# Attention values with v stationary and the result turned through memory

### What is the reference?

```python
# attention: n_global = 8, n_local = 96
scores = scale * (q @ k.T) - slopes * dist         # masked outside the window and the global keys
a = np.exp(scores - scores.max(-1)); a = a / (a.sum(-1) + 1e-9)
x = a @ v                                          # heads side by side: (2, 768, 512)
# first MLP, 512 -> 2048 -> 512
mu, var = x.mean(-1), x.var(-1)
x = x + np.maximum((x - mu) / np.sqrt(var + 1e-6) * g_ln @ w_ch1, 0) @ w_ch2
# second block: over tokens 768 -> 256 -> 768, then over channels 512 -> 1536 -> 512
u = x + (np.maximum(x.T @ w_tok1, 0) @ w_tok2).T
out = u + np.maximum(u @ w_ch1, 0) @ w_ch2
```

### What was edited?

For tiles 4 to 11 the value matmul swaps its operands: v's 64 columns of a head are loaded and the 128 probability columns stream, so the result stands turned, the two heads of a pair on opposite halves of the partitions. VectorE turns it in 32x32 blocks, SyncE's queue writes it to memory in four strips, ScalarE's queue reads it back with rows in order, and ScalarE multiplies each head by its reciprocal sum. Centering comes two rounds after the tile's last values, and x is turned at the third round of the following tile's four for the last tile of a chunk and at the fourth for the others. In each round the extra stands behind the first half of `outward1` and the scores, and on VectorE and ScalarE behind the bias and the weight splits.

```diff
--- before.py
+++ after.py
@@ -110,6 +110,7 @@
         q_laid = nc.dram_tensor("q_laid", (T, 2, GLOB, H, LANES, GLOB), F32, kind="Internal").ap()
         k_laid = nc.dram_tensor("k_laid", (T, 2, GLOB, H, LANES, GLOB), F32, kind="Internal").ap()
         x_spill = nc.dram_tensor("x_spill", (CT, P // GLOB, GLOB, P // GLOB, P), F32, kind="Internal").ap()
+        o_spill = nc.dram_tensor("o_spill", (TT - CT, P, C), F32, kind="Internal").ap()
         dense_x = nc.dram_tensor("dense_x", (B, H, T, P, D), F32, kind="Internal").ap()
 
         w_hi_a = sb("w_hi_a", [P, RING, UNIT], F32R)
@@ -193,7 +194,7 @@
             n, j = g // PAIRS, g % PAIRS
             if g >= ALONE:
 
-                kind, n = ("x", n - 1) if j == (2 if g < STEPS else 1) else ("", 0)
+                kind, n = ("x", n - 1) if j == (2 if n % CT == 0 else 3) else ("", 0)
             elif 1 <= g < PAIRS:
                 kind, n = ("q", 2) if g == 3 else ("", 0)
             elif g >= ALONE - 5:
@@ -258,6 +259,9 @@
         v_patched = sem("v_patched")
         sums_guarded = sem("sums_guarded")
         recip_ready = sem("recip_ready")
+        o_turned = sem("o_turned")
+        o_spilled = sem("o_spilled")
+        o_placed = sem("o_placed")
         x_ready = sem("x_ready")
         stats_ready = sem("stats_ready")
         moments_ready = sem("moments_ready")
@@ -550,8 +554,19 @@
 
                 return min((g + 1) // 2, AHEAD) if g < ALONE else min(AHEAD + 2 * (g - ALONE), UNITS1)
 
+            def spill_out(n):
+
+                sp.wait_ge(o_turned, n - CT + 1)
+                strips = o_spill[n - CT].rearrange("(i r) (a b c) -> b r a i c", r=GLOB, a=KC, c=GLOB)
+                for b in range(LANES):
+                    sp.dma_start(strips[b], x[b * GLOB:(b + 1) * GLOB, n, :].rearrange("p (a i c) -> p a i c", a=KC, c=GLOB)
+                                 ).then_inc(o_spilled, 16)
+
             for u in range(len(units)):
 
+                for n in range(CT, TT):
+                    if u == unit_at(PAIRS * (n + 1) + 1):
+                        spill_out(n)
                 for n in range(1, TT):
                     for kind, load in (("k", load_k), ("q", load_q)):
 
@@ -727,7 +742,7 @@
                     window(g // PAIRS + 1)
                 if g == 0:
                     penalties(pen, dist_of_window, halves[1])
-                if g % PAIRS == 0 and PAIRS <= g <= STEPS:
+                if g % PAIRS == 0 and PAIRS <= g <= PAIRS * CT or g % PAIRS == 2 and PAIRS * (CT + 1) < g <= STEPS + 2:
                     replace_tile(g // PAIRS - 1)
                 if g < ALONE:
                     if g % 2 == 0 and g < 2 * AHEAD:
@@ -837,13 +852,27 @@
                 if pair == 0:
                     pe.wait_ge(v_loaded[n % 3], 16 * (n // 3 + 1))
                     last = n - 2 if n < CT else n - 1
-                    if last >= 0:
+                    if n > CT:
+
+                        pe.wait_ge(o_turned, n - CT)
+                    elif last >= 0:
 
                         pe.wait_ge(x_ready, last + 1)
                     if n >= 1:
 
                         pe.wait_ge(v_patched, n)
                 m = 1 if i == 0 else 2
+                if n >= CT:
+
+                    for j in range(2 - m, 2):
+                        tile = n - 1 + j
+                        for a in range(2):
+                            h = 2 * pair + a
+                            mm = pe.matmul(ps[a * D:(a + 1) * D, O_BANK, pair * P:(pair + 1) * P],
+                                           vt[:, tile % 3, h * D:(h + 1) * D], probsT[:, g % 2, 2 * a + j, :],
+                                           start=j == 2 - m, stop=j == 1)
+                    mm.then_inc(pv_done, 1)
+                    return
                 for a in range(2):
                     h = 2 * pair + a
                     for j in range(2 - m, 2):
@@ -989,14 +1018,14 @@
                 if g % 2 == 0 and ALONE + 1 < g <= STEPS:
                     values(g - 2)
                     values(g - 1)
+                outward1(r - 1, range(CT // 2))
+                if g + 1 < STEPS:
+                    scores(g + 1)
                 if extra_of(g)[0] and g < STEPS + PAIRS:
                     if last_extra > 0:
                         wait_extra(last_extra)
                     extra(g)
                     last_extra = g
-                outward1(r - 1, range(CT // 2))
-                if g + 1 < STEPS:
-                    scores(g + 1)
                 outward1(r - 1, range(CT // 2, CT))
 
             def mlp_chunk(L, c, par, ahead):
@@ -1102,7 +1131,7 @@
                         act.wait_ge(one.o_done, c * (NF1 - 1) + pos // 2)
                 elif u >= WIDE:
 
-                    act.wait_ge(x_ready, TT)
+                    act.wait_ge(o_turned, TT - CT)
                 nc.scalar.copy(w_hi(u), stage[:, u % 3, :]).then_inc(hi_split, 1)
 
             def copy_q(n, bank):
@@ -1165,6 +1194,19 @@
                 nc.scalar.copy(probsT[:, g % 2, kept, :],
                                ps[:, t_bank(g), :].rearrange("p (n q) -> p n q", n=4)[:, kept, :]
                                ).then_inc(probsT_ready, 1)
+
+            def place_out(n):
+
+                act.wait_ge(o_spilled, 16 * LANES * (n - CT + 1))
+                act.dma_start(x[:, n, :], o_spill[n - CT]).then_inc(o_placed, 16)
+
+            def scale_out(n):
+                act.wait_ge(o_placed, 16 * (n - CT + 1))
+                act.wait_ge(recip_ready, n + 1)
+                for h in range(H):
+                    head = x[:, n, h * D:(h + 1) * D]
+                    c = nc.scalar.activation(head, head, ACT.Copy, scale=recip[:, n % 2, h:h + 1])
+                c.then_inc(x_ready, 1)
 
             def patch_v(n):
 
@@ -1256,15 +1298,19 @@
 
                     copy_turned(g)
                     exponents(g + 1)
-                if r:
-                    extra(g)
+                if g % PAIRS == 1 and CT <= g // PAIRS - 1 < TT:
+                    place_out(g // PAIRS - 1)
                 if g % PAIRS == 1 and T <= g // PAIRS + 1 < TT:
                     q_hi(g // PAIRS + 1)
                     k_hi(g // PAIRS + 1)
+                if g % PAIRS == 1 and CT <= g // PAIRS - 1 < TT:
+                    scale_out(g // PAIRS - 1)
                 if g % PAIRS == 0 and g < STEPS:
                     patch_v(g // PAIRS - 1)
                 for _ in range(splits_in(r)):
                     split_hi(next(units))
+                if r:
+                    extra(g)
                 if 0 < r < STEPS - ALONE - 1:
                     exponents(g + 1)
                 if r % NF1 == 2:
@@ -1494,6 +1540,9 @@
                 V.tensor_scalar(recip[:, n % 2, :], sums[:, n % 2, :], 1e-9, None, ALU.add).then_inc(sums_guarded, 1)
                 dve.wait_ge(sums_guarded, n + 1)
                 V.reciprocal(recip[:, n % 2, :], recip[:, n % 2, :]).then_inc(recip_ready, 1)
+                if n >= CT:
+                    V.transpose(x[:, n, :], ps[:, O_BANK, :]).then_inc(o_turned, 1)
+                    return
                 dve.wait_ge(recip_ready, n + 1)
                 V.tensor_tensor(x[:, n, :].rearrange("p (h d) -> p h d", h=H),
                                 ps[:, o_bank(n), :].rearrange("p (h d) -> p h d", h=H),
@@ -1645,15 +1694,15 @@
                     if g % PAIRS == 0 and T <= g // PAIRS + 1 < TT:
                         turn_q(g // PAIRS + 1)
                         turn_k(g // PAIRS + 1)
+                    if g % PAIRS == 0 and g <= STEPS:
+                        finish_tile(g // PAIRS - 1)
+                    if g % PAIRS == 2 and CT <= g // PAIRS - 1 < TT:
+                        center_tile(g // PAIRS - 1)
+                    if g + 1 < STEPS:
+                        add_bias(g + 1)
+                    extra(g)
                     if g % PAIRS == 2 and T <= g // PAIRS + 1 < TT:
                         k_lo(g // PAIRS + 1)
-                    if g % PAIRS == 0 and g <= STEPS:
-                        finish_tile(g // PAIRS - 1)
-                    extra(g)
-                    if g + 1 < STEPS:
-                        add_bias(g + 1)
-                    if g % PAIRS == 0 and g <= STEPS:
-                        center_tile(g // PAIRS - 1)
                 if not pool_has(r):
                     relu_lo(r)
                 if r % NF1 == 3:
```

### Where does the old version spend its time?

One profiled execution on the slowest core, in us unless ns is written; L12 is line 12 of the kernel. 1 busy time (PEld: TensorE's weight loads), 2 busy tenths in 40 slices (PEclk: granted clock), 3 DMA queues, 4 the chain that ended last, 5 costly groups with the idle time before them and its releaser, 6 DMA issues.

```text
span 600.0 us, 8515 instructions
## 1 busy us (share of the span) xinstructions
PE 588.9 (98%) x2950; PEld 498.5 (83%) x2950; DVE 304.3 (51%) x716; ACT 244.7 (41%) x540; POOL 250.4 (42%) x246
## 2 busy tenths in 40 slices
PE   8899999999999999989999999999999999999997
PEld 7888888888888888878888887888888888888886
DVE  6689699577878997543220116862221323231012
ACT  4677575665657564424544445221111111111100
POOL 5853576868586776547667766200000000000000
PEclk9999999999999999999999999999999999999999
DMA  8751656466454623223554544210210112010001
GB/s 179 171 119 43 180 136 155 110 142 152 113 142 105 159 72 93 84 70 115 149 152 138 145 144 122 85 57 1 83 59 0 70 48 83 9 71 0 1 0 71
DMA packets 107836, 57.42 MB, mean 96 GB/s; under 512 B 54676, under 2 KB 96148, under 8 KB 107796
## 3 DMA queue, kind: packets, MB, share of 16 engines
q1 hardware_dynamic: 103280, 55.07, 34.5%
q10 hardware_dynamic: 4516, 1.84, 1.1%
HBM read 50.59 MB, written 9.44 MB: 100 GB/s over the span
## 4 chain that ended last, share of the span: by engine, by line
PE 91%; DVE 4%; ACT 2%; DMA 1%; issue 1%; POOL 1%; ACTq 0%; DVEq 0%
PE ps L749 27%; PE ps L750 27%; PE ps L751 27%; PE ps L851 5%; PE ps L816 2%; PE ps L829 1%; PE ps L771 1%; ACT probs L1155 1%; DMA k_raw<-in_k 1%; DVE probs L1428 1%; POOL w_lo_a L665 1%; DVE recip L1494 1%; DMA stage<-in_moe_w_ch 1%; DVE x L1701 0%; DVE qT_lo L1454 0%
## 5 line engine op out<-in xcount | busy, mean ns | idle before, releaser
L665 POOL TENSOR_TENSOR w_lo_a<-stage,w_hi_a 128x512 fp32r<-128x512 f32 x94 | 124.5, 1345 | 32.9 <-ACT w_hi_a L1106 32.2
L749 PE MATMUL ps<-xT_hi,w_hi_a 128*128 128x512 f32 (+1 forms) x240 | 93.7, 390 | 1.9 <-DVE hT_lo L1542 1.7
L1684 DVE SCALAR_TENSOR_TENSOR hT_lo<-ps,hT_hi 128x512 fp32r<-128x512 f32 x36 | 24.9, 692 | 137.3 <-ACT hT_hi L1292 137.3
L751 PE MATMUL ps<-xT_hi,w_lo_a 128*128 128x512 f32 (+1 forms) x240 | 93.4, 389 | 0.0
L750 PE MATMUL ps<-xT_lo,w_hi_a 128*128 128x512 f32 (+1 forms) x240 | 93.4, 389 | 0.0
L749 PE MATMUL ps<-w_hi_a,hT_hi 128*128 128x512 f32 x232 | 92.4, 398 | 0.0
L751 PE MATMUL ps<-w_hi_a,hT_lo 128*128 128x512 f32 x232 | 90.5, 390 | 0.0
L750 PE MATMUL ps<-w_lo_a,hT_hi 128*128 128x512 f32 x232 | 90.5, 390 | 0.0
L1292 ACT ACTIVATE hT_hi<-ps 128x512 fp32r<-128x512 f32 x36 | 21.5, 598 | 168.1 <-PE ps L751 168.1
L1446 DVE STREAM_TRANSPOSE probsT<-probs 32x256 f32<-32x256 f32 (+1 forms) x212 | 70.5, 333 | 8.4 <-ACT probs L1155 5.6
L1155 ACT ACTIVATE probs<-probs,neg_max 128x256 f32<-128x256 f32 (+1 forms) x96 | 46.4, 485 | 32.9 <-DVE neg_max L1428 32.8
(11 more groups left out here) (144 smaller groups left out, 1028.7 us busy)
## 6 DMA issues: line engine op xcount, KB each, us to landing
stage<-in_moe_w_ch SPq DMA_DIRECT2D x120, 256.0 KB, 2.9
vt<-in_v SPq DMA_DIRECT2D x12, 256.0 KB, 3.3
q_blk<-q_laid SPq DMA_DIRECT2D x12, 256.0 KB, 4.0
x_spill<-xc SPq DMA_DIRECT2D x12, 256.0 KB, 2.1
out<-x SPq DMA_DIRECT2D x12, 256.0 KB, 2.1
q_laid<-in_q SPq DMA_DIRECT2D x48, 32.0 KB, 2.7
k_laid<-in_k SPq DMA_DIRECT2D x48, 32.0 KB, 2.8
xc<-k_laid SPq DMA_DIRECT2D x12, 128.0 KB, 3.1
```

The lines of the kernel that those rows point to most:

```text
L665: nc.gpsimd.tensor_tensor(w_lo(u), stage[:, u % 3, :], w_hi(u).bitcast(F32), ALU.subtract).then_inc(split, 1)
L749: pe.matmul(dst, a_hi, b_hi, start=first, stop=False)
L751: return pe.matmul(dst, a_lo, b_hi, start=False, stop=last)
L1684: V.scalar_tensor_tensor(hT_lo[:, f % 2, :], ps[:, H2_BANK + f % 2, :], 0.0, hT_hi[:, f % 2, :].bitcast(F32), ALU.max, ALU.subtract).then_ ...
```

### How long did it take before?

| | |
|---|---|
| measured, median of 3 | 601.06 us (600.69 to 601.51) |
| profiled execution, its own time | 601.83 us |
| its span in the trace | 600.0 us |
| TensorE matmul busy | 588.9 us, 98% |
| VectorE busy | 304.3 us, 51% |
| ScalarE busy | 244.7 us, 41% |
| GpSimd busy | 250.4 us, 42% |
| granted TensorE clock, page's slices | 9 in each of 40 |
| chain that ended last | TensorE 91%, of it the value matmuls (L851) 5% of the span |

### What did the forecast say?

The prediction took TensorE, busy 30.00 of 30 us, to bound the stretch changed. Its terms: 601.1 - 9 - 2 + 1.7 = 591.8 us, less some gain lost to VectorE, say 593 us, range 585 to 604.

### Did it help?

The kernel now needs 4.1% more time.

The changed kernel takes 625.57 us (median of 6 runs, 624.0 to 628.69) against 601.52 us for the kernel before in the same session (600.69 to 601.86): 24 us slower, ratio 1.041, 95% interval 1.0393 to 1.0428. The profiled execution took 624.0 us.

The account below looks back on a forecast made before the run.

Parts of the forecast that it names:

- The saving on TensorE: Value matmuls of tiles 4 to 11: halved loaded columns and overlapping heads give back likeliest about 9 us, at most 12.7.
- The strongest rival: Value matmuls: 128-column streams take the same 106 ns, heads don't overlap, stalls 0.3 us a tile; 603 us (slower: 0.25).
- The row from which the prediction read that a 128-column stream is no dearer: Kernel's opening: eight records loading and streaming 128 columns, in 1.58 us; read as the load setting the pace.
- most of this lies off the path: Tiles 4 to 11: memory round trip and about 2 us of ScalarE scaling each, mostly hidden; ScalarE busy 19.95 of 30 us.
- The new order was priced at 2 us: Last tile of each chunk turned closer to the next chunk's start: 1 us of waits for each of two chunks.
- The credit for the earlier wait: Centering leaves the place before relu's low half, where TensorE waited 1.71 us; 1.7 us counted as gained.
- the charge beside it: Later turn of each chunk's last tile, closer to the next chunk's start: 1 us of waits at each of two chunks.
- The rival that was priced at 603 us: Same as the strongest rival: later turn and ScalarE's memory wait stall TensorE some 0.3 us a tile (slower: 0.25).

### Why was the prediction wrong?

The change was forecast to take 8 us off 601 us, and the kernel took 24 us longer. (In what follows a step is one pair of heads of one tile of 128 rows, each round of the first MLP carries one step, and the MLP works through chunks of four tiles.) The main cause: each of tiles 4 to 11 now makes a trip through memory, and ScalarE and VectorE, which take their instructions in order, stand waiting for it in front of work that TensorE needs. With the trip taken out and all else kept the kernel took 612.45 us, where the changed one took 625.57 us: 13 us. With a second fault, described below, mended in both, the same pair took 601.99 and 620.02 us: 18 us.

**The saving on TensorE was nearly right in size, and half right in its reason.** The prediction said that loading 64 columns of v instead of 128, and letting the two heads run side by side, would save about 9 us, at most 12.7. The sixteen value records of two steps went from 1.70 to 1.02 us. Against the kernel with the new order alone a quiet round with a full pair fell from 7.76 to 7.19 us: 0.57 us on each of the 12 pairs that run as sixteen records, about 0.1 us on each of the two half ones, and something for the four steps of tile 4, which run one by one (0.84 to 0.59 us each). That makes 7 to 8 us. The reason was the overlap alone. Records start two by two, 7 ns apart, which we read as one of each head, and 109 ns pass from one two to the next. A single record took 112 ns before, and the turns of x, with 128 columns loaded and 128 streamed, start 109 ns apart. So neither the smaller load nor the longer stream moved the pace, and all of the gain is that two run at once. The strongest rival had the pace right (a 128-column stream costs what the old record did) and the overlap wrong. The Trainium skill (TensorEngine Tiling (Array Packing), Key Properties) says that different tiles of the array can load and multiply in parallel; the 7 ns agree with this.

The row from which the prediction read that a 128-column stream is no dearer doesn't say so: eight records in 1.58 us are 198 ns each, nearly twice 106. It comes from the opening of the kernel, where TensorE ran at half pace (equal matmuls of 128x128 start 0.21 us apart until 11.3 us and 0.11 us apart from 13.9 us on; in the kernel with the new order and the chain moved the same stretch has a granted clock of 0.50). At full clock the turns' 109 ns bear the conclusion out, so it was right by luck.

**The step that failed is "most of this lies off the path".** The prediction put the trip and ScalarE's scaling at nothing, because ScalarE was busy only 19.95 of 30 us and x is turned a round later. A busy share says nothing about an in-order queue that has to stand. Per tile ScalarE waited up to 1.8 us for the write and up to 3.4 us for the read, then scaled for 2.0 us; 16.2 us of scaling in all. Behind stood the casts of weights, on them GpSimd's low halves (for the casts of one set of weight buffers it waited 35.4 us, against 13.1 before and 22.2 without the trip), and on these the matmuls of the first MLP. On VectorE the centering waited 19.1 us for the scaled tile, against 6.8 us without the trip, ahead of the bias for the next step. With seven of the eight scalings left out, and all waits for transfers kept, the time was 616.36 us, so the length of the scaling matters too. With the transfers issued but waited for by nobody it was 616.85 us, 4.4 us above no transfers: traffic and SyncE's held queue are about a third of the 13 us, the waits the rest.

**Which queue waits can't be picked freely.** Moving the wait and the scaling behind ScalarE's other work of the round gave 620.25 us: GpSimd's wait fell to 14.3 us, the level of the kernel before, while VectorE's wait for the scaled tile rose to 31.4 us. So the loss is not in one badly placed instruction. The likeliest reading, argued and not tested, is that the chain of turn, write, read, scale and center is too long for the two rounds of some 13 us that it was given.

**The new order was priced at 2 us, less 1.7 for a wait that goes, and cost 8.** The kernel before with the new order alone took 608.94 us. The prediction allowed 1 us for each chunk start and saw VectorE at 27 of 30 us, but drew from it only that a faster TensorE would wait. It did not look at which instructions now share a round. Centering a tile two rounds later put it, in the rounds of steps 22 and 38, before k's low half and the 3.8 us chain for the reciprocal standard deviation; the probabilities were turned some 4 us late, and the round of step 40 grew from 7.75 to 12.85 us. With that chain moved two rounds on, the same order took 603.01 us and the round 7.76 us. The effects don't add up: in the whole changed kernel this collision is partly hidden behind other waits, and moving the chain gave back 4 to 6 us of 24 (4.4 by the ratios to the kernel before of the same session, 5.6 by the times). And even without the trip the faster value matmuls hardly showed: with the chain moved, the new order alone took 603.01 us and the swapped values without the trip 601.99 us. Of the 7 to 8 us saved, 4.3 went at the start of chunk 2 (next paragraph), the rest in smaller waits.

**The credit for the earlier wait was right, the charge beside it too small.** The 1.7 us wait at step 48 did go (the round fell from 9.14 to 6.71 us with the values changed, 7.29 with the order alone). But the last x tile is now turned at step 50, one round before the next chunk needs it, and its high half is cast behind three weight casts that wait for loads (seen in the kernel without the trip and with the chain moved). The two rounds of steps 50 and 51 took 10.88 us before, 15.31 with the order alone, 13.87 with the order alone and the chain moved, 18.21 without the trip and with the chain moved, and 21.74 in the changed kernel.

**Half clock came on top.** After the longer waits the granted clock fell to the lower of its two levels, 1.2 against 2.4 GHz: at 240 to 244 us its mean was 0.66, at 297 to 303 us 0.53, and 512-column matmuls started 0.43 us apart and not 0.23. Four such stretches, 17 us in all, begin within or right after the long rounds of steps 27, 38, 43 and 50; as far as TensorE worked through them, about half of that time, some 8 us of the 24, is the price (an estimate). We take it for a consequence of the waits: the kernel before, which hardly waits, shows no such stretch within the rounds of steps 24 to 51.

The rival that was priced at 603 us, in which the later turn of x and ScalarE's wait for the trip stall TensorE some 0.3 us a tile, named the right mechanism and missed its size: 24 us of loss and 7 to 8 us of saving lost again are some 31 us, about 4 us a tile and not 0.3.

What stays open: whether a later centering (three rounds after the values) would fit the trip, and how much of the 18 us is ScalarE's queue and how much VectorE's. Neither was run. The share of the traffic was measured only with the collision in place.

### What carries over to other kernels?

A round trip put into a chain of in-order engines is to be costed as a stretch of time in each queue that waits for it: write down, round by round, what stands behind that wait and who needs it, since a busy share of two thirds can hide that the engine has to be on time. When a piece of work is moved "a round later", list what it meets there, above all on the engine with the fullest window. A faster TensorE pays only where the others have slack to follow: here 7 to 8 us gained were spent before they showed, even without the trip. And before a row is read as a price, divide by its count and look at the pace of its neighbours: the opening ran at half clock.

### What did the runs show of the hardware?

- Full-precision matmuls with 64 columns loaded and 128 streamed, which write the lower and the upper half of the output partitions in turn, leave records two by two, 7 ns apart, and 109 ns from one two to the next; with 128 loaded and 64 streamed single records start 112 ns apart, with 128 loaded and 128 streamed (turns of x) 109 ns. Sixteen took 1.02 us against 1.70, the way in and out included. A load record lasted 137 ns and 191 ns.
- Eight scalings of 128x64 by ScalarE, each in place, took 2.0 us, where VectorE took 0.69 us for the whole 128x512 tile, read from the matmuls' output.
- Instructions of VectorE on 128x4 elements took 0.16 to 0.18 us alone, but additions, subtractions and multiplications (TENSOR_TENSOR, TENSOR_SCALAR) took up to 1.27 us, and 2.4 us twice, while a TENSOR_TENSOR of GpSimd ran. In the traces of all ten kernels 91 of them took over 0.7 us, and each of the 91 ended 17 to 31 ns after the end of one of GpSimd's; of the 29 short ones 28 met none. Reciprocals of the same size took 0.17 to 0.18 us beside GpSimd too. So such an instruction of VectorE waits for GpSimd's to end, and the chain of five took 1 us or 3.8 us accordingly.
